# Expert attention: scores issued two rounds ahead of the transposes, with a third pair of probability buffers

**Trace summary.** One profiled execution on the slowest core, in us unless ns is written; L12 is line 12 of the kernel. 1 busy time (PEld: TensorE's weight loads), 2 busy tenths in 40 slices (PEclk: granted clock), 3 DMA queues, 4 the chain that ended last, 5 costly groups with the idle time before them and its releaser, 6 DMA issues.

```text
span 586.7 us, 12200 instructions
## 1 busy us (share of the span) xinstructions
PE 550.1 (94%) x5008; PEld 482.5 (82%) x5008; DVE 340.7 (58%) x696; ACT 261.8 (45%) x656; POOL 233.0 (40%) x285
## 2 busy tenths in 40 slices
PE   6789899999899999999989999999998999999987
PEld 5678789998559899999656999999965899999754
DVE  3998959613476882930458685582236866630451
ACT  2757544223664533322464553332256462322564
POOL 5658565311354641431235464133034554230241
PEclk9989999999999999999999999999999999999999
DMA  8980111200003112101002120100000200000002
GB/s 294 362 300 29 66 31 44 73 31 1 3 0 123 32 42 73 38 37 31 2 1 63 61 73 1 31 1 1 1 2 2 82 2 1 1 0 2 2 1 82
DMA packets 8935, 29.62 MB, mean 50 GB/s; under 512 B 1200, under 2 KB 1200, under 8 KB 8880
## 3 DMA queue, kind: packets, MB, share of 16 engines
q1 hardware_dynamic: 6256, 24.12, 12.5%
q10 hardware_dynamic: 2624, 4.72, 2.5%
HBM read 24.12 MB, written 4.72 MB: 49 GB/s over the span
## 4 chain that ended last, share of the span: by engine, by line
PE 74%; DVE 11%; POOL 6%; issue 4%; ACT 3%; DMA 1%; POOLq 0%
PE MM L507 20%; PE MM L509 18%; PE MM L508 18%; PE SC L465 4%; POOL c_prob L1304 3%; PE OA L661 3%; PE MM L612 3%; PE OA L496 2%; ACT c_prob L824 2%; PE TR L481 2%; DVE c_negmax L1135 2%; PE TR L640 2%; POOL prob L1247 1%; DVE row_inv L1000 1%; DVE mix L1032 1%
## 5 line engine op out<-in xcount | busy, mean ns | idle before, releaser
L1276 POOL TENSOR_TENSOR k_lo<-ring,k_hi 128x288 fp32r<-128x288 f32 x64 | 54.3, 850 | 98.4 <-ACT k_hi L805 98.4
L1304 POOL TENSOR_SCALAR c_prob<-c_prob,c_inv,gates 128x512 f32<-128x512 f32 (+3 forms) x64 | 41.9, 663 | 127.8 <-DVE c_inv L1145 127.8
L507 PE MATMUL MM<-k_hi,wv_hi 128*128 128x288 f32 x256 | 76.1, 297 | 4.8 <-DVE ring L1063 2.6
L507 PE MATMUL MM<-act_hi,wk_hi 128*128 128x288 f32 x256 | 77.4, 302 | 0.0
L508 PE MATMUL MM<-k_lo,wv_hi 128*128 128x288 f32 x256 | 75.5, 295 | 0.0
L508 PE MATMUL MM<-act_lo,wk_hi 128*128 128x288 f32 x256 | 75.4, 294 | 0.0
L509 PE MATMUL MM<-k_hi,wv_lo 128*128 128x288 f32 x256 | 75.3, 294 | 0.0
L509 PE MATMUL MM<-act_hi,wk_lo 128*128 128x288 f32 x256 | 75.2, 294 | 0.0
L1077 DVE RECIPROCAL gate_r<-gate_r 128x288 f32<-128x288 f32 x32 | 62.5, 1953 | 1.1
L1057 DVE TENSOR_TENSOR ring<-ring 128x288 f32<-128x288 f32 x64 | 41.5, 656 | 25.6 <-ACT ring L818 25.3
L1032 DVE SCALAR_TENSOR_TENSOR mix<-xT,one_less,mix 128x288 f32<-128x288 f32 x64 | 50.9, 796 | 7.3 <-ACT mix L918 6.2
(11 more groups left out here) (173 smaller groups left out, 1361.6 us busy)
## 6 DMA issues: line engine op xcount, KB each, us to landing
qkT<-in_qk SPq DMA_DIRECT2D x16, 591.5 KB, 3.9
vn<-in_v SPq DMA_DIRECT2D x16, 432.0 KB, 3.8
out_x<-c_prob ACTq DMA_DIRECT2D x16, 224.0 KB, 2.4
raw_wk_lo<-in_w_k SPq DMA_DIRECT2D x4, 512.0 KB, 16.2
raw_wv_lo<-in_w_v SPq DMA_DIRECT2D x4, 512.0 KB, 18.5
raw_wr_lo<-in_w_r SPq DMA_DIRECT2D x2, 512.0 KB, 8.5
out_x<-c_prob ACTq DMA_DIRECT2D x4, 256.0 KB, 2.4
raw_cv_lo<-in_c_v SPq DMA_DIRECT2D x1, 520.0 KB, 18.3
```

Source lines behind the costliest of these rows:

```text
L507: nc.tensor.matmul(dst, w2[0], x2[0], start=first, stop=False)
L1276: nc.gpsimd.tensor_tensor(lo, ring[:, ITEM[u] % RING, :], hi.bitcast(fp32), ALU.subtract)\
L1304: nc.gpsimd.tensor_scalar(prob_tile(u), prob_tile(u), c_inv[:, u:u + 1], gate, ALU.mult, ALU.mult).then_inc(c_prob, 1)
```

**Old kernel.**

| | us |
|---|---|
| median of 3 runs (lowest to highest) | 588.32 (588.18 to 590.5) |
| time of the profiled execution | 588.47 |
| its span | 586.7 |
| TensorE matmul busy | 550.1 (94%) |
| VectorE busy | 340.7 (58%) |
| ScalarE busy | 261.8 (45%) |
| GpSimd busy | 233.0 (40%) |
| granted TensorE clock | 0.997 |

**Reference program.**

```python
# 1. windowed attention: 8 heads of 64, window 32, half the heads dilated by 4
# 2. channel mix with a sigmoid gate
k = np.maximum(xk @ w_k, 0.0)                  # 512 -> 1024
v = k * k @ w_v                                # 1024 -> 512
x = 1.0 / (1.0 + np.exp(-(xr @ w_r))) * v
# 3. four experts, each a causal attention head, the best 2 of 4 per token
logits = x @ w_gate                            # -> topk and weights w
for e in range(4):
    q, k, v = x @ wq[e], x @ wk[e], x @ wv[e]  # head of 64
    scores = scale * (q @ k.transpose(0, 2, 1))
    scores = np.where(causal, -1e9, scores)
    a = np.exp(scores - scores.max(-1, keepdims=True))
    a /= a.sum(-1, keepdims=True) + 1e-09
    out += gate_of_token[e] * (a @ v @ wo[e])
```

**Change tried.** The scores of tile k+2 are issued before the transposes of tile k instead of behind them, for all k above 0. Tile 1's scores now use SC, as tile 0's do, and are issued between the projections `kq 6` and `kq 7`, once the exponentials of tile 0 are done; tile 2 is the first that uses MM. A third pair of probability buffers is placed in the ring's area and in the windowed attention's probability buffer. ScalarE's copy `y_raw` comes behind the exponentials of its round.

```diff
+        cp.append(at("c_prob4", [128, S], fp32, 2 * K2 + 4 * XR + RING * HALF - S))
+        cp.append(nc.alloc_sbuf_tensor_at("c_prob5", [128, S], fp32, offset=nc.lookup_mloc(prob_).addr))
+        CP_SETS = len(cp) // 2
...
+        def scores_in(k):
+            return (MM, SC)[k % 2] if k else SC
...
-            return cp[k % 2 * 2 + h][:, 0:(i + 1) * TC if i < NT - 1 else S]
+            return cp[k % CP_SETS * 2 + h][:, 0:(i + 1) * TC if i < NT - 1 else S]
...
-            if k >= 2:
-                pe.wait_ge(c_exp, b * UNITS + TILE_UNITS[k - 2].stop)
+            if k == 2:
+                for n in range(2):
+                    pe.wait_ge(mm_out[n], b * (MMS // 2) + (O0 + 1 - n) // 2 + 1)
+            else:
+                before = max(k - 2, 0)
+                if k > 0:
+                    pe.wait_ge(c_exp, b * UNITS + TILE_UNITS[before].stop)
...
-            for n in range(2):
-                pe.wait_ge(mm_out[n], b * (MMS // 2) + (O0 + 1 - n) // 2 + 1)
-            pe_scores(pe, b, 1)
+                if (what, n) == ("kq", 6):
+                    pe_scores(pe, b, 1)
             pe.wait_ge(x_ready, pe_attention_batches(b) * PAIRS * 2)
-            for u in TILE_UNITS[0]:
-                pe_turn(pe, b, u)
             for k in range(PAIR_TILES):
-                if k + 2 < PAIR_TILES:
+                if 0 < k < PAIR_TILES - 2:
                     pe_scores(pe, b, k + 2)
-                if k + 1 < PAIR_TILES:
-                    for u in TILE_UNITS[k + 1]:
-                        pe_turn(pe, b, u)
-                pe_attend(pe, b, k)
+                for u in TILE_UNITS[k]:
+                    pe_turn(pe, b, u)
+                if k == 0:
+                    pe_scores(pe, b, 2)
+                else:
+                    pe_attend(pe, b, k - 1)
+            pe_attend(pe, b, PAIR_TILES - 1)
...
             for k in range(PAIR_TILES):
                 for u in TILE_UNITS[k]:
                     act_c_turned(act_, b, u)
-                if k == NT:
-                    act_y_raw(act_, b)
                 if k + 2 < PAIR_TILES:
                     for u in TILE_UNITS[k + 2]:
                         act_c_exp(act_, b, u)
+                if k == NT:
+                    act_y_raw(act_, b)
```

More of the change, by code:

```diff
@@ L281, in build @@
         cv = at("c_v", [TC, NT, NV], fp32, 2 * K2 + 3 * XR)
-        assert 2 * K2 + 4 * XR + RING * HALF <= 10112 and NT * NV <= XR + RING * HALF
+        assert 2 * K2 + 4 * XR + RING * HALF <= 10112 and NT * NV + S <= XR + RING * HALF
+        assert S <= TA * KA
         assert 4 * S <= K2 and 2 * EP * S <= 2 * XR and 4 * S == K2
@@ L571, in own @@
             return slice(D * h, D * (h + 1))
+        def scores_in(k):
+            return (MM, SC)[k % 2] if k else SC
         def score_area(k, h):
-            return bank((SC, MM)[k % 2], h)
+            return bank(scores_in(k), h)
         def scores_of(u):
@@ L580, in scores_of @@
             if i == NT - 1:
-                return (SC, MM)[k % 2][:, 0:S]
+                return scores_in(k)[:, 0:S]
             return score_area(k, h)[:, 0:(i + 1) * TC]
@@ L596, in pe_scores @@
                     pe.wait_ge(mm_out[idx % 2], b * (MMS // 2) + idx // 2 + 2)
-            if k >= 2:
-                pe.wait_ge(c_exp, b * UNITS + TILE_UNITS[k - 2].stop)
+            if k == 2:
[5 more added lines that the diff above has]
+                    pe.wait_ge(c_exp, b * UNITS + TILE_UNITS[before].stop)
             if i == NT - 1:
                 cut = i * TC
-                both = (SC, MM)[k % 2]
+                both = scores_in(k)
                 for lo, hi in ((0, cut), (cut, S)):
```

**Forecast.** TensorE was taken to set the pace in the expert stages, with the path leaving it every other tile. From 588.3 us, less 12.9 of waits and 1 of pipeline drain, plus 3 remaining: 577.4 us, range 573.5 to 582.5.

**After the run.**

| | before | after |
|---|---|---|
| median, us (lowest to highest) | 589.02 (588.18 to 590.5), 4 runs | 571.31 (570.93 to 572.62), 4 runs |
| profiled execution, us | 588.47 | 571.48 |
| its span, us | 586.7 | 569.7 |
| TensorE matmul busy, us | 550.1 | 544.0 |
| TensorE weight loads busy, us | 482.5 | 483.7 |

The forecast started from 588.3 us, the median of three of these four times of the kernel before.

The account below looks back on a forecast made before the run.

Parts of the forecast that it names:

- The direction and the mechanism: Expert stages: almost a second round between scores and transposes, about 5 us against the 2.8 us chain, removes most of 10.9 us.
- the term for what a wait costs beyond its idle row: TensorE in the expert stages: each wait also drains the matmul pipeline, put at 1 us for 31 waits.
- The bound: TensorE's waits: at most 12.9 us gained by the rows, 10.9 for scaled probabilities and 2.0 for the last projection.
- The idle part: TensorE's waits in the expert stages: 12.9 us to go, less 3 us for a few waits that remain.
- the 3 us that were to stay: Four expert stages: waits left by a two-round loop through ScalarE, above all for tile 1 behind the last projection's copy.
- The way to the slow side: ScalarE's fixed order paces every round, 40 rounds each losing about 0.4 us: about 592 us; chance of slower 0.03.

**Why the prediction was right on the mechanism and wrong on the size.**

**The direction and the mechanism were right.** The forecast said that TensorE's own work stays the same and that a second round between scores and transposes takes the trip through VectorE, ScalarE and GpSimd off the path; TensorE's waits for scaled probabilities fell from 10.9 us to 1.2. With the new order alone, tile 1's scores left behind the last projection, the kernel took 573.63 us against 589.5; with only tile 1's scores moved among the projections it took 585.83 against 590.08. So the order makes most of the 17.7 us. By the length of an expert stage, which runs four times, the two bring 3.63 and 0.77 us, and together 4.14, so they overlap by about 1 us over the four.

**The step that failed** is the term for what a wait costs beyond its idle row: the forecast put the emptied matmul pipeline at 1 us for 31 waits, 0.03 each. Over the four expert stages TensorE's busy time fell by 6.5 us (31.72 to 30.10 us a stage) with the same matmuls at the same granted clock; the 50 transposes of a stage alone went from 8.67 to 7.57 us. When 128 waits for TensorE's own last matmul were put into the channel mix, each cost 0.23 us on average, and 0.21 of it (27.1 / 128) was booked as busy; in the stretch where the stream was otherwise unbroken it was 0.32 and 0.26. Before a matmul comes the load of its weights, its stationary operand, and it is this load that waits (in a transpose the probabilities are the weights). A stage of the changed kernel has eight such waits fewer (12 less 4), and 1.62 / 8 = 0.20 us. These are other matmuls than those of the added waits, so 0.20 and 0.21 agree in size, not to the hundredth. This is the main cause of the miss: the gain had 16.6 us in the stages, 10.0 from idle rows and 6.5 from rows called busy, where the forecast had 1.

The trace shows why: matmuls of a stream start 0.13 us apart while each record lasts 0.29 us, so a record is mostly overlap; before a wait the last record's whole length is paid, and it looks like work. The Trainium skill, "TensorE: Matmul & The Clock Gate", in "Step-by-step: what each phase is for", says the same, that one matmul's drain overlaps the next one's fill only back to back; the run with added waits agrees. By the constant that the Trainium skill, "TensorE: Matmul & The Clock Gate", gives in "Single matmul latency" for a bfloat16 matmul (398 cycles at 2.4 GHz beside the columns) a wait would cost an estimated 0.17 us; the run with float32 operands shows 0.23 on average and 0.32 in an unbroken stream, which counts.

**The bound came from the wrong rows.** The count of 31 waits and their 12.9 us were those of the matmul rows, and the weight loads' rows had 48, 23.8 us in all. They would have been the better bound, and their difference between the two kernels, with the row that the new wait enters, is 16.8 us. The Trainium skill, "Perfetto Trace Analysis", in "Identifying the Most-Contended Engine", calls matmul busy no good measure of how close a kernel is to its limit, as matmuls are pipelined, and points to matmul FLOPs and the weight loads' busy share. This trace agrees: weight load busy stayed at 482.5 and 483.7 us, so its share rose from 82% to 85% of the span, while matmul busy fell by 6.1 us for the same matmuls.

**The idle part was right in size, not in content.** Forecast: 12.9 - 3 = 9.9 us; the four stages show 10.0. But the 3 us that were to stay were expected at tile 1, behind the last projection's copy. TensorE's matmul rows show no wait there. What stayed was 1.2 us before the last tile's transposes, and 2.9 us of a wait that the forecast did not see: the value product of tile 5 waits until the first expert pair's results have been copied out of PSUM, and the change puts that copy behind two more exponentials.

**The way to the slow side was the wrong one.** The forecast feared ScalarE's fixed order in every round, and its sum for that does not come out: 40 rounds losing 0.4 us are 16 us, about 604 us, and its 592 us need a loss of 0.1 a round. With the copy of the transposes first, as in the change, that order binds twice in a stage and not ten times: the chain runs 2.8 us over ScalarE's copies, exponentials and results copy in mid-stage, and 3.3 us over ScalarE and GpSimd for the last tile. It binds harder with the exponentials first: 585.36 us, with 14.3 us of transposes waiting for the copy of those before. The real trap was the late results copy (the first expert pair's, out of PSUM): alone in the old order it cost 9.9 us (599.95 us, four waits of 2.0 us), in the new order putting it early again brought nothing (572.67 us against 571.31, as the wait only moved to the scaled probabilities).

**The third pair of buffers is not needed.** With two pairs the kernel took 572.13 us, no difference beyond the noise, and its stages were equal to the hundredth of a microsecond, since ScalarE copies the transposes of tile k before it writes tile k+2's exponentials.

**What to carry to other kernels.**

Price a wait of TensorE from the idle rows of the weight loads, or add a fixed sum for each wait to the matmul rows' idle time, here 0.20 to 0.26 us, because the matmul rows book the emptied pipeline as work. Where a tile's trip through other engines is about as long as one round, issue its first step a round earlier, and then look at what shares an in-order engine with it: a copy that is harmless in one order of rounds cost 9.9 us in the other. Once the stage is within a few per cent of its busy time, moving the last wait mostly moves it: three attempts shortened the stage by 0.65 us at best and the total by nothing measurable.

**What the runs showed of the hardware that was not expected.**

One wait of TensorE for its own last 128x288 matmul took 0.32 us in an otherwise unbroken stream, of which 0.26 appeared as busy time, and 0.23 and 0.21 as the average of all 128. A wait of 0.33 us in the weight loads' rows, for the second expert's probabilities of one tile, left no idle time in the matmul rows at all. In the stretch with the many small float32 transposes and the value products the granted clock stayed at 1.00, the 2.4 GHz level, before and after, with idle time at 3.72 or 1.20 us a stage, so none of the gain came from the clock.
